# A depthwise convolution and two feed-forward layers on one core: the start and the end of the work put in another order

### What does this kernel compute?

```python
def _attn_ref(x, weight_gen):  # x (2, 4096, 192), weight_gen (2, 4096, 8, 7)
    w = np.exp(weight_gen - np.max(weight_gen, axis=-1, keepdims=True))
    w = w / (np.sum(w, axis=-1, keepdims=True) + 1e-09)
    x_pad = np.concatenate([np.zeros((B, pad, D)), x], axis=1)   # pad = 6
    idx = np.arange(S)[:, None] + np.arange(K)[None, :]
    x_unf = x_pad[:, idx, :].reshape(B, S, K, H, group)
    return np.einsum('bshk,bskhg->bshg', w, x_unf).reshape(B, S, D)

def _moe_ref(x, w_in, w_out):                    # (8192, 192), (192, 2048), (2048, 192)
    h = x @ w_in
    return np.maximum(0.01 * h, h) @ w_out

def _moe2_ref(x, w_in, w_out):                   # the same sizes
    r = np.maximum(x @ w_in, 0.0)
    return (r * r) @ w_out

reference = _moe2_ref(_moe_ref(_attn_ref(x, weight_gen)))      # float32 throughout
```

### What does the change do?

- The operand of the idle matmuls is cleared by DVE ahead of its first softmax, no longer by GpSimd behind the identity; twelve idle pairs run ahead of the first product, before five.
- The tap logits of chunk 1 are loaded ahead of the first weight pieces; chunk 1's softmax begins before segment 0, its exp stands ahead of the segments on ACT, and the third weight piece's high part is made a step later.
- Chunk 1's seven tap products go into two partial sums, before four; 32 transposes are made of them, before 64, and DVE makes 12 operations, before 10.
- Chunk 2's softmax and sums are moved forward within segments 1 and 2, and the turn in segment 2 stands behind `down` 2, before behind `down` 4.
- The last step's gate is made in halves of 512 columns. Its `down` makes all products of the remainder (64 of the 192 output features) first, then the main ones; the remainder is folded, transposed and copied by itself, and the last copies are shared between ACT and DVE.

```diff
...
-    LATE_TURNS = (0, 2)
+    LATE_TURNS = (0,)
...
     SECOND_OPS = []
-    for i in range(K // 2):
-        SECOND_OPS += [("times", K - 1 - 2 * i, i), ("times", K - 2 - 2 * i, K // 2), ("plus", i, K // 2)]
-    SECOND_OPS += [("times", 0, K // 2)]
+    for t in range(K - 1, -1, -1):
+        part = 0 if t > 2 else 1
+        if t in (K - 1, 2):
+            SECOND_OPS += [("times", t, part)]
+        else:
+            SECOND_OPS += [("times", t, 2), ("plus", part, 2)]
...
         FIRST = [total, prod[0][:, :], prod[1][:, :]] + wide
-        SECOND = [total, wide[2], prod[1][:, :], prod[0][:, :]]
-        assert len(FIRST) == K - 1 and len(SECOND) == K // 2 + 1
+        SECOND = [total, wide[2], prod[0][:, :]]
+        assert len(FIRST) == K - 1
...
+        last_rest_done = sem("last_y_rest_done")
+        last_rest_folded = sem("last_y_rest_folded")
+        last_rest_copied = sem("last_y_rest_copied")
+        last_main_copied = sem("last_y_main_copied")
+        last_low_turned = sem("last_low_rows_transposed")
+        last_rest_turned = sem("last_y_rest_transposed")
+        last_out_act = sem("last_rows_out_by_act")
+        last_out_dve = sem("last_rows_out_by_dve")
...
-                sync.wait_ge(turned_taken, TURNS.index(("turn", c * 2 + 3 if c < NCH - 2 else SEGS - 1)
-                                                       if c < NCH - 1 else ("last turn",)) + 1)
+                if c < NCH - 1:
+                    sync.wait_ge(turned_taken, TURNS.index(("turn", c * 2 + 3 if c < NCH - 2 else SEGS - 1)) + 1)
+                else:
+                    sync.wait_ge(last_out_act, 2)
+                    sync.wait_ge(last_out_dve, 1)
                 sync.dma_start(out_rows[:, c * (TPC * D):(c + 1) * (TPC * D)],
...
             load_first()
+            load_first_taps(1)
             load_in_piece(0)
...
             load_in_piece(1)
-            load_first_taps(1)
             load_second()
...
                                    base=-half * HP, pattern=[[-1, HP]], channel_multiplier=1).then_inc(ident_step, 1)
-            pool.memset(GH[3][:, 0, :].bitcast(fp32), 0.0).then_inc(idle_ready, 1)
...
+            def last_step():
+                n = SEGS * PR - 1
+                act.wait_ge(h_ready, n + 1)
+                for i in range(2):
+                    act.activation(unit[:, i, :], hb[PAIR[("up", n)]][:, i, :], ACT.Relu).then_inc(u_ready, 1)
+                for i in range(2):
+                    act.wait_ge(g_ready, n + 1 + i)
+                    act.activation(GH[n % 4][:, i, :], gate[n % 2][:, i, :], ACT.Copy).then_inc(ghi_ready, 1)
+            def last_out():
+                act.wait_ge(last_rest_done, 1)
+                act.activation(fold_rest[:, :], yr[0][:, :], ACT.Copy).then_inc(last_rest_copied, 1)
+                act.wait_ge(down_done, SEGS * PR)
+                act.activation(fold_main[:, :], ym[0][:, :], ACT.Copy).then_inc(last_main_copied, 1)
+                act.wait_ge(stored, 16 * (NCH - 1))
+                act.wait_ge(last_rest_turned, 1)
+                act.activation(y_tok[:, :, P:D], hb[1 - PAIR[("last turn",)]][:, 0, 0:QC].rearrange("p (t d) -> p t d", d=REST),
+                               ACT.Copy).then_inc(last_out_act, 1)
+                act.wait_ge(y_turned, NCH)
+                act.activation(y_tok[:, :, 0:HP], hb[PAIR[("last turn",)]][:, 0, 0:QC].rearrange("p (t d) -> p t d", d=HP),
+                               ACT.Copy).then_inc(last_out_act, 1)
...
                 for j in range(PR):
+                    if s * PR + j == SEGS * PR - 1:
+                        last_step()
+                        continue
                     up_out(s, j)
...
                     if s == 0:
-                        if j == 0:
-                            exp_of(1)
+                        if j == 1:
                             in_hi(2)
-                        if j == 1:
                             out_hi(1)
...
                             out_hi(4)
+                            exp_of(2)
                         if j == 2:
-                            exp_of(2)
                             in_hi(5)
...
             in_hi(1)
+            exp_of(1)
             for s in range(SEGS):
                 segment(s)
-            fold(SEGS - 1)
-            y_out(NCH - 1, PAIR[("last turn",)])
+            last_out()
...
-                    relaxed = what == "times" and 0 < i < len(SECOND_OPS) - 1
+                    relaxed = what == "times" and i > 0 and SECOND_OPS[i - 1][0] == "times"
                     dve.wait_ge(conv_op, before(1) + SOFT + (i - 1 if relaxed else i))
...
-            IN_SECOND = {2: (0, 1), 3: (2, 3, 4, 5), 4: (6, 7), 5: (8,), 6: (9, 10), 7: (11, 12)}
-            IN_THIRD = {0: (13,), 2: (14,), 3: (15,), 4: (16,), 5: (17, 18)}
+            IN_SECOND = {2: (7, 8), 3: (9, 10), 4: (11,), 5: (12,), 6: (13,), 7: (14,)}
+            IN_THIRD = {0: (15,), 2: (16,), 3: (17,), 4: (18,)}
             IN_UP = {0: (0, 1), 2: (2, 3, 4, 5, 6), 3: (7, 8, 9), 4: (10, 11), 5: (12, 13), 6: (14, 15), 7: (16,)}
...
-                if j == 1:
+                if j == 0:
                     for i in range(2, SOFT):
                         softmax(1, i).then_inc(conv_op, 1)
-                    second_sums(range(2))
+                if j == 1:
+                    second_sums(range(3))
                     in_lo(2)
                 if j == 2:
-                    second_sums(range(2, 3))
                     out_lo(1)
-                    second_sums(range(3, 4))
+                    second_sums(range(3, 5))
                 if j == 3:
-                    second_sums(range(4, 6))
+                    second_sums(range(5, 7))
                 if j == 4:
                     in_lo(3)
-                    second_sums(range(6, 7))
+                    second_sums(range(7, 8))
                     out_lo(2)
                 if j == 5:
-                    second_sums(range(7, len(SECOND_OPS)))
+                    second_sums(range(8, len(SECOND_OPS)))
                 if j == 6:
...
+            def last_step():
+                n = SEGS * PR - 1
+                dve.wait_ge(glo_ready, n - 1)
+                for i in range(2):
+                    dve.wait_ge(u_ready, NCH * PR + i)
+                    dve.scalar_tensor_tensor(gate[n % 2][:, i, :], hb[PAIR[("up", n)]][:, i, :], 0.0, unit[:, i, :],
+                                             ALU.max, ALU.mult).then_inc(g_ready, 1)
+                for i in range(2):
+                    dve.wait_ge(ghi_ready, n + 1 + i)
+                    dve.tensor_tensor(GL[n % 4][:, i, :], gate[n % 2][:, i, :], GH[n % 4][:, i, :].bitcast(fp32),
+                                      ALU.subtract).then_inc(glo_ready, 1)
+            def last_fold():
+                def by_t(t):
+                    return t.rearrange("p (a t c) -> p a t c", a=2, c=HP)
+                dve.wait_ge(last_rest_copied, 1)
+                dve.tensor_tensor(stage[:, :].rearrange("p (t a c) -> p a t c", a=2, c=HP), by_t(yr[1][:, :]),
+                                  by_t(fold_rest[:, :]), ALU.add).then_inc(last_rest_folded, 1)
+                dve.wait_ge(last_main_copied, 1)
+                dve.tensor_tensor(y_main[:, :].rearrange("p (t a c) -> p a t c", a=2, c=HP), by_t(ym[1][:, :]),
+                                  by_t(fold_main[:, :]), ALU.add).then_inc(y_taken, 1)
+                dve.wait_ge(stored, 16 * (NCH - 1))
+                dve.wait_ge(y_turned, NCH)
+                dve.tensor_copy(y_tok[:, :, HP:P], hb[PAIR[("last turn",)]][:, 1, 0:QC].rearrange("p (t d) -> p t d", d=HP)
+                                ).then_inc(last_out_dve, 1)
...
                 for j in range(PR):
+                    if s * PR + j == SEGS * PR - 1:
+                        last_step()
+                        continue
                     gate_of(s, j)
...
                         if j == 0:
+                            conv_ops(2, range(2))
                             in_lo(4)
+                            conv_ops(2, range(2, 7))
                         if j == 2:
...
+            dve.memset(GH[3][:, 0, :].bitcast(fp32), 0.0).then_inc(idle_ready, 1)
             for i in range(SOFT):
...
             in_lo(0)
+            for i in range(2):
+                softmax(1, i).then_inc(conv_op, 1)
             x_lo_main(0, PAIR[("first turn",)])
...
             out_lo(0)
-            for i in range(2):
-                softmax(1, i).then_inc(conv_op, 1)
             for s in range(SEGS):
                 segment(s)
-            fold(SEGS - 1)
-            fold_end(SEGS - 1)
+            last_fold()
...
                 pe.wait_ge(idle_ready, 1)
-                idle(5)
+                idle(12)
                 main = [hb[0][:, i, 0:QC] for i in range(2)]
...
                 main, rest = ([hb[PAIR[key]][:, i, a:a + QC] for i in range(2)] for a in (0, QC))
-                for b in range(len(SECOND)):
```

(41 more changed lines are left out.)

### What does the profiler show before the change?

The page is one execution under the profiler, slowest core; times in us unless marked ns, Lnnn a source line. Parts: engine busy times, 40 slices in busy tenths (PEclk is TensorE's granted clock), DMA queues, the critical chain, the costliest instruction groups (busy, mean ns, idle before and its releaser), DMA issues.

```text
span 1174.0 us, 22924 instructions
## 1 busy us (share of the span) xinstructions
PE 1159.0 (99%) x10290; PEld 1088.7 (93%) x10290; DVE 854.6 (73%) x1036; ACT 668.6 (57%) x816; POOL 4.2 (0%) x12
## 2 busy tenths in 40 slices
PE   7999999999999999999999999999999999999997
PEld 5888998999999999999999999999999999999996
DVE  7688776877767787677776768777687776774664
ACT  6565655556465564655655555555555656556553
POOL 1000000000000000000000000000000000000000
PEclk9999999999999999999999999999999999999999
DMA  7210001010000101001010010100101000000000
GB/s 207 70 54 13 27 15 39 15 39 15 15 25 15 39 15 38 2 14 39 15 39 1 15 39 15 39 1 15 39 15 39 15 30 10 15 1 15 1 1 28
DMA packets 15379, 31.62 MB, mean 27 GB/s; under 512 B 1590, under 2 KB 10932, under 8 KB 15280
## 3 DMA queue, kind: packets, MB, share of 16 engines
q1 hardware_dynamic: 15280, 30.14, 7.9%
HBM read 23.84 MB, written 6.29 MB: 26 GB/s over the span
## 4 chain that ended last, share of the span: by engine, by line
PE 98%; ACT 1%; DVE 1%; POOL 0%; issue 0%; POOLq 0%; DVEq 0%; ACTq 0%
PE h_pair L867 45%; PE y_main_psum L912 30%; PE y_rest_psum L916 20%; PE y_rest_psum L795 0%; PE h_pair L846 0%; PE h_pair L802 0%; PE h_pair L849 0%; PE h_pair L832 0%; POOL x_window L317 0%; PE h_pair L835 0%; PE y_main_psum L802 0%; ACT w_in_parts L331 0%; DVE g_lo L680 0%; DVE g L671 0%; ACT g_hi L414 0%
## 5 line engine op out<-in xcount | busy, mean ns | idle before, releaser
L867 PE MATMUL h_pair<-x_parts,w_in_parts 64*128 64x512 f32 x4590 | 612.7, 391 | 1.4 <-ACT g L406 0.9
L867 PEld LDWEIGHTS h_pair<-x_parts,w_in_parts 64*128 64x128 f32 x4590 | 531.8, 185 | 32.4 <-ACT g L406 1.4
L912 PE MATMUL y_main_psum<-g_hi,w_out_parts 64*128 64x512 f32 x2048 | 533.5, 394 | 0.1
L680 DVE TENSOR_TENSOR g_lo<-g,g_hi 128x1024 fp32r<-128x1024 f32 x256 | 313.0, 1223 | 150.2 <-ACT g_hi L414 87.0
L912 PEld LDWEIGHTS y_main_psum<-g_hi,w_out_parts 64*128 64x128 f32 x2048 | 346.3, 185 | 13.8 <-DVE g_lo L680 0.5
L916 PE MATMUL y_rest_psum<-g_lo,w_out_parts 64*128 64x512 f32 x1024 | 299.2, 391 | 0.0
L912 PE MATMUL y_main_psum<-g_lo,w_out_parts 64*128 64x512 f32 x1024 | 298.8, 391 | 0.0
L916 PE MATMUL y_rest_psum<-g_hi,w_out_parts 64*128 64x512 f32 x1024 | 298.4, 391 | 0.0
L402 ACT ACTIVATE g_hi<-h_pair 128x1024 fp32r<-128x1024 f32 x128 | 131.6, 1028 | 191.5 <-PE h_pair L867 191.2
L414 ACT ACTIVATE g_hi<-g 128x1024 fp32r<-128x1024 f32 x128 | 135.9, 1061 | 171.2 <-DVE g L671 171.2
L671 DVE SCALAR_TENSOR_TENSOR g<-h_pair,u 128x1024 f32<-128x1024 f32 x128 | 156.4, 1222 | 71.1 <-ACT u L408 70.6
(11 more groups left out here) (85 smaller groups left out, 473.1 us busy)
## 6 DMA issues: line engine op xcount, KB each, us to landing
x_window<-in_x_dram SPq DMA_DIRECT2D x14, 960.0 KB, 4.6
out_dram<-raw_w_in SPq DMA_DIRECT2D x16, 384.0 KB, 2.3
raw_w_out<-in_moe_w_out_dram SPq DMA_DIRECT2D x16, 192.0 KB, 2.7
tap_logits<-in_weight_gen_dram SPq DMA_DIRECT2D x16, 112.0 KB, 4.6
raw_w_in<-in_moe_w_in_dram SPq DMA_DIRECT2D x8, 192.0 KB, 3.3
raw_w_in<-in_moe_w_in_dram SPq DMA_DIRECT2D x24, 64.0 KB, 2.9
x_window<-in_x_dram SPq DMA_DIRECT2D x1, 768.0 KB
x_window<-in_x_dram SPq DMA_DIRECT2D x4, 141.8 KB
```

The lines of the kernel that those rows point to most:

```text
L680: dve.tensor_tensor(GL[n % 4][:, :, :], gate[n % 2][:, :, :], GH[n % 4][:, :, :].bitcast(fp32), ALU.subtract).then_inc(glo_ready, 1)
L867: last = pe.matmul(h[:, i, :], w[r, slot, a, c], v[r, slot, b, :], start=first, stop=end)
L912: return pe.matmul(ym[rows][:, :], w[r, c], g[r, i, :], start=start, stop=stop)
```

### What were the times without the change?

| | |
|---|---|
| time, median of 3 | 1177.14 us (1176.37 to 1177.92) |
| the profiled execution's time | 1175.79 us |
| its span in the profile | 1174.0 us |
| PE matmul, busy | 1159.0 us (99%), 10290 instructions |
| PE weight load, busy | 1088.7 us (93%) |
| DVE, busy | 854.6 us (73%), 1036 instructions |
| ACT, busy | 668.6 us (57%), 816 instructions |
| POOL, busy | 4.2 us |
| DMA | 31.62 MB, mean 27 GB/s |

### Faster or slower?

Faster: a run takes 0.52% less time than it did.

The changed kernel takes 1171.24 us (median of 6, 1170.46 to 1171.68); the kernel before, on the same chip, 1176.76 us (median of 6, 1175.73 to 1180.88). The ratio is 0.9948, 95% interval 0.9933 to 0.9963. The ratio comes out near that of the means, in which the 1180.88 us of the kernel before counts; between the medians the difference is 5.5 us.

A forecast was written before the change was run, and what follows sets the result against it. TensorE, busy for 99% of the span, was taken to bound the kernel. The terms -3.5 - 1.0 - 0.9 + 1.1 + 0.3 = -4.0 us gave 1173.1 us from 1177.14, range 1171.2 to 1175.2.

The forecast's parts named there:

- The end: Last step: g_lo in time, less work behind the last main products, store starting near 1167.8, not 1171.27; -3.5 us.
- the middle: Chunk 1's sums, softmax and conversion, and segment 2's turn: -1.0 for transposes, -0.9 for a wait, +0.3 for the turn.
- 32 transposes: Chunk 1's turn: two buffers turned in place of four take 32 transposes off TensorE, 0.5 us per 16; -1.0 us.
- a traced wait of TensorE: First step: with exp and the weight piece moved out, TensorE's wait for g goes; -0.9 us.
- the earlier turn: Segment 2: the turn comes 6.8 us earlier, when DVE has just ended its sums; +0.3 us.
- The start: Before the first product: TensorE begins near 4.9, but twelve idle pairs last until about 9.8, delaying everything behind; +1.1 us.

The follow-up runs named there:

- the end alone: Kernel before with only the last step's changes (gate halves, remainder first, folds and transposes in parts, shared last copies): 1173.40 us, ratio 0.9974.
- a close relative: Changed kernel with five idle pairs first and later idle pairs only behind the first two products and the last, four fewer: 1170.31 us, ratio 0.9942.
- the start alone: Kernel before with only DVE clearing the idle operand and twelve idle pairs, not five, ahead of the first product: 1177.33 us, ratio 1.0004.
- the middle alone: Changed kernel with the clearing, the five idle pairs and the last step of the kernel before: 1173.59 us, ratio 0.9968.
- the tokens behind the weights: Kernel before with chunk 1's tokens (0.96 MB) asked for behind the second output and third input weight pieces: 1175.67 us, ratio 0.9994.

### Why was the prediction right in direction and too small?

The forecast was 4.0 us faster, 1173.1 us. Measured are 6.1 us (ratio 0.9948, 0.9933 to 0.9963), 5.5 between the medians.

The end was right. The forecast was -3.5 us, from halves of the last gate, remainder products first, and fold, transposes and copies in parts. With the end alone the kernel before came to 0.9974 of itself, -3.1 us, and the traces give 3.15 from the last `up` to the end; the 3.5 were 0.4 too many, which hid a little of what follows.

The step that failed is the price of the middle (chunk 1's sums and softmax, the third weight piece's conversion, the turn in segment 2). The forecast said -1.0 for 32 transposes, -0.9 for a traced wait of TensorE, +0.3 for the earlier turn, -1.6 in all. With all of these alone the kernel before went from 1177.10 to 1173.59 us, ratio 0.9968: 3.5 to 3.8 us. The transposes were sized well: with two partial sums alone the trace shows 1.0 us less, the ratio was 0.9988 and the difference of the medians 0.75 us. What was mis-sized was the term of 0.9 us for TensorE's wait: with 1.0 us for the transposes and 0 to 0.3 for the turn taken off, 2.2 to 2.8 us are left for it.

The main cause of the underestimate is that the traced wait of 0.9 us was a good case, and was not even all of that case: between the first `up` and chunk 1's transposes the changed kernel's trace is 1.2 us shorter than that of before. In step 0 of segment 0 ACT stood, between two evacuations that TensorE waited for, at the conversion of a weight piece, whose transfer does not land at the same time in every execution. In the one profiled it did not wait at all; in the trace of the kernel with the end alone it waited 0.33 us and TensorE 1.4 for g, and that stretch was 0.5 us longer. Moving that one statement a step later in the kernel before gave -1.4 us (0.9988), of which 0.7 us show in the traces even where the conversion does not wait. Putting it back into the changed kernel with five idle pairs took it from 1169.07 and 1169.80 us to 1171.64 (1.3 us above a close relative on the same chip), and its trace, with a wait of 0.89 us for the transfer, is 1.4 us longer in that stretch. Taking a competing transfer of 0.96 MB out of its way, with no engine's order changed, gave -0.85 us between medians. The ratio's interval (0.9986 to 1.0003) alone does not exclude nothing, but 16 of 21 executions of the kernel before were slower than the slowest of its 11, and its median of 1175.67 us is within 0.1 us of the traced execution of before (1175.79), the one without the wait. The exp moved forward alone, with the conversion left where it was, gave 0.9993 (0.9984 to 1.0002): ACT came earlier and waited 0.90 us for the same transfer.

The scatter agrees in part. On the chip where the parts were timed alone, the kernel before scattered over 4.1 us, with the start alone over 3.8, with the end alone over 3.4, and with the middle alone over 0.5 (5 executions), so the wide scatter belongs to the middle. Which statement makes it is less sure: with the conversion moved the scatter was 1.9 us, with the tokens behind the weights 1.3, beside 3.8 of the kernel before; but with the conversion and the tokens left as before, two partial sums alone had 2.5, most of it one execution, and the ranges come from different chips and numbers of runs. No trace caught an execution of the unchanged start and first steps above 1177 us. The longest wait of the conversion in a trace is 0.90 us, and the traces make up 1.2 us (no wait) to 1.7 us (a wait of 0.33) of the 2.2 to 2.8; that later landings in untraced executions make up the rest is argued, not shown.

The earlier turn in segment 2 was forecast as +0.3 us, for a wait for the sums. The wait is there, 0.22 us, but it is paid for: behind the late turn TensorE stopped between two `up`, 5.10 us apart in place of 4.41. The traces of before and after differ by -0.3 us over the stretch; with the late turn put back alone, the stretch took 120.73 us, within the 120.59 to 120.85 of the traces with the early one, and timing could not tell. So the term is 0 to -0.3, not +0.3.

The start was forecast as +1.1 us, since twelve idle pairs last until after the first products are ready, to 9.8 us. All twelve ran at the early pace (24 matmuls in 5.49 us), the first transpose stood at 10.24, and the traces of before and after differ by 1.59 us at the first `up`. Timed, the start alone costs the kernel before only 0.5 us (1.0004, interval -0.6 to +1.4 us), and the changed kernel 1.2 to 2.0: on one chip it took 1171.00 us with twelve pairs and 1169.80 with five. Two reasons for less than 1.59 are argued from traces, and no run separates them: in executions whose first weight pieces land late, ACT, which converts them ahead of the first input, keeps TensorE waiting anyhow (1.1 to 1.4 us in four traces), and a later input hides that; and in some executions TensorE's faster pace comes late, as the last section shows, which costs time only where transposes are already running. With the start of before the first `up` stood anywhere from 14.30 to 15.54 us in eight traces, with twelve pairs at 16.31, 16.39 and 16.52.

The parts add up: +0.5, -3.8 and -3.1 make -6.4 us, beside -6.1 for the whole. There is a lesson in the base too. The sum was made from waits of an execution of 1175.79 us and subtracted from a median of 1177.14; the waits that made that difference of 1.3 us were in no row.

Open is how much of the remaining scatter comes from the first pieces' landing and how much from the time at which TensorE's pace rises. Moving the first output piece behind the input, to take ACT off that wait, lost more elsewhere (1171.42 us). Which executions get early landings, and why, no run shows.

### What carries over to other kernels?

A statement in an in-order engine's stream that waits for a load, placed between two results that the bounding engine waits for, costs by that load's landings in all executions, not what one trace shows; compare the profiled execution's time with the median, and where the trace is the faster one, look for such places. Moving the statement one step, to where nothing waits for the engine, removed cost here, and most likely scatter with it. Idle work put ahead to reach the faster pace has to end when the first real work is ready: here the first product was ready at 6.6 us, with five pairs its transposes began at 7.3 to 7.8 us, and with twelve at 10.2.

### What did the hardware show?

The same first weight piece, behind the same transfers, was ready for ACT at 10.00, 10.20, 10.31, 10.99, 11.24, 11.46 and 11.91 us in seven traces; with 112 KB more (the tap logits) ahead of it, in the eleven others, at 10.35 to 13.02. The Trainium skill, page "DMA: Bandwidth & Descriptors", section "Latency and other measured facts", gives the access latency of HBM as 0.2 us on average and 2 us at high load. A spread of this order, 1.9 us in the seven, agrees with it, but no run here separates that latency from queueing in the DMA engines, whose share in the trace of before was 0.76 from 3 to 6 us and full from there to 14.

TensorE's pace doubled at a time that differs from trace to trace. Pairs of 64-column transposes started 0.11 us apart before it and 0.06 after. With the same start as the kernel before, the last slow and the first fast pair stood at 8.5 and 9.0 us in the trace of the kernel with the tokens behind the weights, but at 11.3 and 11.7 in that of the kernel with these and the conversion a step later:

```profile
8.41 0.34 PE L802 MATMUL h_pair<-identity,conv_out 64*128 64x64 f32 x2
8.52 0.34 PE L802 MATMUL y_main_psum<-identity,conv_out 64*128 64x64 f32 x2
...
9.02 0.23 PE L802 MATMUL h_pair<-identity,tap_product 64*128 64x64 f32 x2
9.07 0.24 PE L802 MATMUL y_main_psum<-identity,tap_product 64*128 64x64 f32 x2
```

```profile
11.18 0.34 PE L802 MATMUL h_pair<-identity,tap_product 64*128 64x64 f32 x2
11.29 0.34 PE L802 MATMUL y_main_psum<-identity,tap_product 64*128 64x64 f32 x2
...
11.74 0.23 PE L802 MATMUL h_pair<-identity,g 64*128 64x64 f32 x2
11.79 0.24 PE L802 MATMUL y_main_psum<-identity,g 64*128 64x64 f32 x2
```

TensorE had been busy since its first matmul at 5.50 us in both. The last transpose of chunk 0 started at 13.35 and at 14.48 us, so 1.1 us of the start can hang on this alone. With DVE's clearing and five pairs the pace rose at 8.8 us in one trace and at 10.6 in another of the same kernel, so the traces do not show that the earlier clearing brought the faster pace sooner. The granted clock reads 1.00, the upper of its two levels, in the slow and in the fast stretch, so at the start the pace has to be read from the matmuls. With four of the small idle pairs left out the faster pace stayed.
